# Odd halves in pairs of steps, wide scores in piece order, second expert scaled by ScalarE in the first half

## The edit

Odd halves issue their scores in pairs of steps, as even halves do, and their outputs in pairs. The scores of odd step i now lie in banks 0 to 2 (even i) or 3 to 5 (odd i), and the transposes of a step go to the same banks after the exponentials have read them. Two wide score tiles of 640 or 768 columns share three banks, so the middle bank holds the end of the first expert and the beginning of the second; the four pieces are issued in the order (second, 0 to 256), (first, 0 to 512), (second, 256 to end), (first, 512 to end), and the last waits for the first by a semaphore. The hidden groups are placed two, one, two, one, two. probT gets a second buffer. In the first half, from step 2 on, VectorE makes the factor of the second expert, and ScalarE applies it.

```diff
+def odd(h):
+
+    return h % 2 == 1
+
+
 def pt_bank(h, m, k):
 
     if h == 0:
         return (7, 5)[k]
+    if odd(h):
+        return 3 * (m % 2) + k
     if paired(h):
         return (4 + m % 2, 2 * (m % 2))[k]
     return 4 + k
@@ -77,12 +85,12 @@
 
 def probT_block(h, m, j):
 
-    return (m % 2 * STEPS if paired(h) else 0) + j
+    return (m % 2 * (STEPS if paired(h) else 2 * NC) if h > 0 else 0) + j
 
 
 def o_cols(h, m):
 
-    lo = m % 2 * P if paired(h) else 0
+    lo = m % 2 * P if h > 0 else 0
     return slice(lo, lo + P)
 
 
@@ -111,18 +119,12 @@
     if i < FT and paired(hh + 1):
         return (7, 6, 4, 7, 4, 7, 7, 3)[i]
     if i < FT and hh != LAST:
-        return 6 if i == 1 else 7
+        return (7, 6, 7, 7, 6, 7, 7, 6)[i]
     return RING[i % 3] if hh == LAST else RING[i - FT]
 
 
 def r_bank(h, t):
     return (4, 5, 6)[t]
-
-
...
+            if not odd(h):
+                return bank[:, 2 * (i % 2) + e, :]
+            base = 3 * (i % 2)
             if qt_of(h, i) < 4:
-                lo = 2 * (i % 2) + e
-                return bank[:, lo, :]
-            return bank[:, 2 * e:2 * e + 2, :].rearrange("p a x -> p (a x)")
+                return bank[:, base + e, :]
+            return bank[:, base:base + 3, :].rearrange("p a x -> p (a x)")[:, e * S:(e + 1) * S]
 
...
+            def scale_second(m):
+
+                w = width(0, m)
+                act.wait_ge(factor_ready, m - SPLIT + 1)
+                a.activation(prob[:, m % 2, w:2 * w], prob[:, m % 2, w:2 * w], ACT.Copy,
+                             scale=factor[:, m:m + 1]).then_inc(prob_scaled_a, 1)
+
...
+            def odd_attention(h):
+
+                exponentials(h, 0)
+                exponentials(h, 1)
+                relu(h - 1, 0)
+                relu(h - 1, 1)
+                transposed(h, 0)
+                square(h - 1, 0)
+                relu(h - 1, 2)
+                transposed(h, 1)
+                square(h - 1, 1)
+                square(h - 1, 2)
+                exponentials(h, 2)
+                exponentials(h, 3)
+                relu(h - 1, 3)
+                relu(h - 1, 4)
+                transposed(h, 2)
+                square(h - 1, 3)
+                relu(h - 1, 5)
+                transposed(h, 3)
+                square(h - 1, 4)
+                square(h - 1, 5)
+                exponentials(h, 4)
+                exponentials(h, 5)
+                relu(h - 1, 6)
+                relu(h - 1, 7)
+                transposed(h, 4)
+                transposed(h, 5)
+                square(h - 1, 6)
+                square(h - 1, 7)
 
...
+                if h == 0 and m >= SPLIT:
+                    d.tensor_tensor(factor[:, m:m + 1], rinv[:, 2 * m + 1:2 * m + 2],
+                                    gate[:, m // QM, 2 * (m % QM) + 1:2 * (m % QM) + 2], ALU.mult).then_inc(factor_ready, 1)
+                for e in range(1 if h == 0 and m >= SPLIT else 2):
                     d.tensor_scalar(prob[:, m % 2, e * w:(e + 1) * w], prob[:, m % 2, e * w:(e + 1) * w],
                                     rinv[:, 2 * m + e:2 * m + e + 1], gate[:, m // QM, 2 * (m % QM) + e:2 * (m % QM) + e + 1],
                                     ALU.mult, ALU.mult).then_inc(prob_scaled, 1)
 
...
                 if h == 0 and i == 0:
                     pe.wait_ge(first_evicted, 4 * HC)
-                elif i >= 1 and (h == 0 or qt >= 4):
+                elif i >= 1 and h == 0:
                     pe.wait_ge(prob_ready, h * TILES + 2 * i)
+                elif i == 1 and odd(h):
+                    pe.wait_ge(r_ready, (h - 1) * HC + 1)
+                elif i >= 2 and odd(h):
+                    pe.wait_ge(pt_ready, parts_until(h, i - 1))
                 elif i >= 2:
                     pe.wait_ge(prob_ready, h * TILES + 2 * i - 2)
-                for lo in range(0, w, 512):
-                    hi = min(w, lo + 512)
-                    for e in range(2):
-                        rows = slice(HD * e, HD * e + HD)
-                        x = mm(scores(h, i, e)[:, lo:hi], qk_sb[rows, m, q0:w], qk_sb[rows, QM + m, lo:hi],
-                               stop=not masked_by_pe(h, i) or hi != w)
-                        if not masked_by_pe(h, i) and hi == w:
-                            x.then_inc(score_psum, 1)
+                pieces = [(1, 0, 256), (0, 0, 512), (1, 256, w), (0, 512, w)] if w > 512 else [(0, 0, w), (1, 0, w)]
+                for e, lo, hi in pieces:
+                    rows = slice(HD * e, HD * e + HD)
+                    if lo == 512:
+                        pe.wait_ge(part_psum, h // 2 * 2 * QM + i - QM + 1)
+                    x = mm(scores(h, i, e)[:, lo:hi], qk_sb[rows, m, q0:w], qk_sb[rows, QM + m, lo:hi],
+                           stop=not masked_by_pe(h, i) or hi != w)
+                    if not masked_by_pe(h, i) and hi == w:
+                        x.then_inc(score_psum, 1)
+                    if w > 512 and (e, lo) == (1, 0):
+                        x.then_inc(part_psum, 1)
...
             def transposes(h, m):
 
-                pe.wait_ge(prob_scaled, h * TILES + 2 * m + 2)
+                if h > 0:
+                    pe.wait_ge(prob_scaled, h * TILES - (STEPS - SPLIT) + 2 * m + 2)
+                else:
+                    pe.wait_ge(prob_scaled, min(m, SPLIT) + m + (2 if m < SPLIT else 1))
+                    if m >= SPLIT:
+                        pe.wait_ge(prob_scaled_a, m - SPLIT + 1)
                 if h == 0 and m == 2 * QM:
                     pe.wait_ge(state_sum, NC - 1)
                 for k, (j, nj) in enumerate(parts(h, m)):
@@ -1127,25 +1158,11 @@
                     if paired(h):
                         if k == 0 and m in (2, 4):
                             pe.wait_ge(relu_ready, (h - 1) * FT + m + 1)
-                    elif k == 0 and m >= 1:
+                    elif k == 0 and m >= 1 and h == 0:
                         pe.wait_ge(pt_ready, K)
-                    if k == 2 and m >= 1:
-                        pe.wait_ge(oT_ready, h * STEPS + m)
                     for jj in range(nj):
                         x = tr(bank[:, pt_bank(h, m, k), jj * P:(jj + 1) * P], prob[:, m % 2, (j + jj) * P:(j + jj + 1) * P])
                     x.then_inc(pt_psum, 1)
-
...
-            def attention_step(h, i, fill):
-                if i < STEPS:
-                    score_step(h, i)
-                for q in fill_a(i)[0] if fill else ():
-                    mix(h - 1, q)
-                if 2 <= i < STEPS + 2:
-                    output(h, i - 2)
-                for q in fill_a(i)[1] if fill else ():
-                    mix(h - 1, q)
-                if 1 <= i <= STEPS:
-                    transposes(h, i - 1)
 
             def attention_pair(h, p):
 
@@ -1165,6 +1182,43 @@
                     else:
                         output(h, m - 2)
 
+            def group(hh, m):
+
+                for q in range(KT * m, KT * (m + 1)):
+                    mix(hh, q)
+
+            def odd_attention(h):
+
+                score_step(h, 0)
+                score_step(h, 1)
+                group(h - 1, 0)
+                group(h - 1, 1)
+                transposes(h, 0)
+                group(h - 1, 2)
+                transposes(h, 1)
+                score_step(h, 2)
+                score_step(h, 3)
+                output(h, 0)
+                output(h, 1)
+                group(h - 1, 3)
+                group(h - 1, 4)
+                transposes(h, 2)
+                group(h - 1, 5)
+                transposes(h, 3)
+                score_step(h, 4)
+                score_step(h, 5)
+                output(h, 2)
+                output(h, 3)
+                group(h - 1, 6)
+                group(h - 1, 7)
+                transposes(h, 4)
+                transposes(h, 5)
+
+            def last_outputs(h):
+
+                output(h, STEPS - 2)
+                output(h, STEPS - 1)
+
```

More of the change, by code:

```diff
@@ L39 @@
 STEPS = HC * QM
+SPLIT = QM
 TILES = 2 * STEPS
@@ L119, in r_bank @@
     return (4, 5, 6)[t]
-def fill_a(i):
-    groups = {0: ((), ()), 1: ((0, 1), ()), 2: ((), (2,)), 3: ((), (3,)), 4: ((), (4,)), 5: ((), (5,)), 6: ((6,), (7,))}[i]
-    return tuple([q for g in place for q in range(KT * g, KT * (g + 1))] for place in groups)
 def fill_b(s, k):
@@ L189, in build @@
         rinv = sb("rinv", [P, TILES])
+        factor = sb("factor", [P, STEPS])
         oT_sb = sb("oT_sb", [P, QM, TOK])
@@ L198, in build @@
         out_sb = sb("out_sb", [P, 2, F])
-        shared = sb("shared", [P, 6 * S])
+        shared = sb("shared", [P, 8 * S])
         prob = shared[:, 0:4 * S].rearrange("p (a x) -> p a x", a=2)
-        probT = shared[:, 4 * S:6 * S]
+        probT = shared[:, 4 * S:8 * S]
         x2 = shared[:, 0:KT * (TOK + 1)].rearrange("p (t x) -> p t x", t=KT)
@@ L227, in build @@
         score_masked = sem("score_masked")
-        prob_scaled = sem("prob_scaled")
+        prob_scaled, part_psum = sem("prob_scaled"), sem("part_psum")
```

(65 more changed lines are left out.)

## The program it belongs to

```python
def reference(**kwargs):
    attn_out = _attn_ref(**attn_kwargs)           # a linear attention, step by step over 768 tokens
    B, H, S, D = attn_out.shape                   # 4, 8, 768, 48
    x = np.ascontiguousarray(attn_out.transpose(0, 2, 1, 3)).reshape(B, S, H * D)
    x = _moe_ref(x=x, **moe_kwargs)
    return _moe2_ref(x=x, **moe2_kwargs)
...
# in _moe_ref, for each of E = 4 experts, Hd = 64
    q = x @ wq[e]
    k = x @ wk[e]
    v = x @ wv[e]
    scores = scale * (q @ k.transpose(0, 2, 1))
    causal = np.triu(np.ones((S, S), dtype=bool), 1)
    scores = np.where(causal, -1000000000.0, scores)
    scores = scores - scores.max(-1, keepdims=True)
    a = np.exp(scores)
    a /= a.sum(-1, keepdims=True) + 1e-09
    ye = a @ v @ wo[e]
    # out += gate weight of the token's two best experts * ye
...
# in _moe2_ref
    k = np.maximum(xk @ w_k, 0.0)                 # 384 -> 1024
    v = k * k @ w_v                               # 1024 -> 384
    r = 1.0 / (1.0 + np.exp(-(xr @ w_r)))
    return (r * v).astype(np.float32)
```

## Where the time went without the edit

| what | before |
|---|---|
| time, median of 3 | 681.75 us (681.61 to 681.83) |
| profiled execution, its time | 681.72 us |
| profiled execution, its span | 680.0 us |
| PE busy | 667.8 us (98%) |
| DVE busy | 389.6 us (57%) |
| ACT busy | 322.1 us (47%) |
| chain that ended last, by engine | PE 94%, DVE 3%, POOL 1%, issue 1% |
| granted TensorE clock | 9 tenths or more in all 40 slices |
| VectorE in one 640-wide step of an odd half: mask, two maxima, one copy of the output, two scalings | 0.43, 1.56, 0.28, 1.14 us |
| the same in a 768-wide step | 0.43, 1.82, 0.28, 1.27 us |
| ScalarE in a 640-wide and in a 768-wide step: one exponential | 0.80 us, 0.90 us |

### Profiler output for the unedited kernel

One profiled execution on the slowest core, in us unless ns is written; L12 is line 12 of the kernel. 1 busy time (PEld: TensorE's weight loads), 2 busy tenths in 40 slices (PEclk: granted clock), 3 DMA queues, 4 the chain that ended last, 5 costly groups with the idle time before them and its releaser, 6 DMA issues.

```text
span 680.0 us, 12287 instructions
## 1 busy us (share of the span) xinstructions
PE 667.8 (98%) x4800; PEld 445.7 (66%) x4800; DVE 389.6 (57%) x771; ACT 322.1 (47%) x805; POOL 155.9 (23%) x200
## 2 busy tenths in 40 slices
PE   7998999999999999999999999999999999999998
PEld 7876656676667665676666666676666666566554
DVE  6989986392856476546574819647387224561200
ACT  2457556423662166722665236662267223663340
POOL 7664710061204420027010712005320000000000
PEclk9999999999999999999999999999999999999999
DMA  9997600005300170000800052000000000000000
GB/s 241 305 351 204 182 0 1 1 12 147 117 1 1 63 211 2 1 1 25 249 2 0 13 154 109 1 0 2 36 1 0 1 25 13 0 1 13 24 0 35
DMA packets 36921, 43.35 MB, mean 64 GB/s; under 512 B 2560, under 2 KB 27264, under 8 KB 36608
## 3 DMA queue, kind: packets, MB, share of 16 engines
q1 hardware_dynamic: 36864, 42.57, 21.0%
HBM read 37.84 MB, written 4.72 MB: 63 GB/s over the span
## 4 chain that ended last, share of the span: by engine, by line
PE 94%; DVE 3%; POOL 1%; issue 1%; ACT 0%; DVEq 0%; POOLq 0%
PE bank L1028 82%; PE bank L1032 6%; PE bank L1224 3%; PE bank L1220 3%; DVE idec L730 1%; DVE shared L778 1%; DVE att L818 1%; DVE nmax L764 0%; POOL rk_sb L390 0%; ACT shared L494 0%; DVE dec L722 0%; ACT ktok L563 0%; POOL rk_sb L388 0%; POOL state L362 0%; DVE state L839 0%
## 5 line engine op out<-in xcount | busy, mean ns | idle before, releaser
L1028 PE MATMUL bank<-wv_sb,k_sb 128*128 128x384 f32 x384 | 139.4, 497 | 0.0
L1028 PE MATMUL bank<-xk_sb,wk_sb 128*128 128x384 f32 x384 | 133.8, 494 | 0.0
L1028 PEld LDWEIGHTS bank<-xk_sb,wk_sb 128*128 128x128 f32 x384 | 69.7, 190 | 45.1 <-issue 4.5
L1028 PEld LDWEIGHTS bank<-wv_sb,k_sb 128*128 128x128 f32 x384 | 67.5, 190 | 38.8 <-issue 3.7
L730 DVE RECIPROCAL idec<-dec 112x260 f32<-112x260 f32 x48 | 82.8, 1754 | 0.6
L421 POOL TENSOR_TENSOR state<-state,carry 112x512 f32<-112x512 f32 x20 | 25.9, 1295 | 247.3 <-DVE state L837 130.9
L494 ACT ACTIVATE shared<-bank,nmax 128x128 f32<-128x128 f32 (+5 forms) x96 | 59.8, 629 | 35.8 <-DVE nmax L764 35.5
L1028 PE MATMUL bank<-xT_sb,wqk_sb 128*128 128x384 f32 (+1 forms) x240 | 64.1, 424 | 0.6 <-ACT xT_sb L569 0.6
L751 DVE TENSOR_TENSOR out_sb<-bank,sg_sb 128x384 f32<-128x384 f32 x24 | 13.3, 556 | 87.6 <-PE bank L1028 87.3
L551 ACT ACTIVATE att<-ident,bonus 128x128 f32<-128x128 f32 x192 | 58.1, 391 | 10.3 <-DVE bonus L738 10.3
L764 DVE TENSOR_REDUCE nmax<-bank 128x1 f32<-128x128 f32 (+5 forms) x96 | 55.4, 619 | 10.1 <-PE bank L1028 8.9
(11 more groups left out here) (91 smaller groups left out, 908.8 us busy)
## 6 DMA issues: line engine op xcount, KB each, us to landing
rk_sb<-in_rk SPq DMA_DIRECT2D x24, 384.0 KB, 6.6
v_sb<-in_v SPq DMA_DIRECT2D x24, 256.0 KB, 6.8
w_sb<-in_wT SPq DMA_DIRECT2D x24, 227.5 KB, 4.9
r_sb<-in_rT SPq DMA_DIRECT2D x24, 224.0 KB, 5.0
k_sb<-in_kT SPq DMA_DIRECT2D x24, 224.0 KB, 5.8
out<-out_sb SPq DMA_DIRECT2D x24, 192.0 KB, 1.9
wk_sb<-in_w_k SPq DMA_DIRECT2D x1, 1536.0 KB, 10.4
wv_sb<-in_w_v SPq DMA_DIRECT2D x1, 1536.0 KB, 15.1
```

Source lines behind the costliest of these rows:

```text
L1028: return nc.tensor.matmul(out, lhsT, rhs, start=start, stop=stop)
```

## Measured

New time over old: 0.9918, so faster.

The changed kernel takes 675.88 us (median of 4 runs, 675.65 to 676.60), against 681.68 us for the kernel before on the same chip (681.27 to 681.83). The ratio is 0.9918, 95% interval 0.9900 to 0.9935: it is faster by 5.8 us, or 0.8%.

What follows compares the result with a forecast made beforehand. The prediction took TensorE, busy for 98% of the span, to bound the kernel where the change acts. It summed 681.75 - 4.3 (fewer switches) - 0.8 (first-half scaling) = 676.6 us, range 673.8 to 681.2.

Steps and rivals of the forecast that it cites:

- The step that TensorE bounds the odd halves: Odd halves: TensorE busy 98% of the span, groups without gaps, so gains come only from switches between product kinds and waits.
- The first alternative: Odd-half group heads: the remainder is the semaphore wait's price, 0.07 to 0.19 us each; 64 more waits add 4.5 to 12 us.
- The step that sized the switches: Odd halves: pairing joins scores twice, outputs three times, hidden groups twice, transposes once; 1.07 us each, 4.3 in four.
- The step on the first half: First half: ScalarE shortens TensorE's 2.0 us wait for VectorE's scaling, but its own queue is full; gain counted 0.8 us.
- The step that there would be no new wait in the odd halves: Odd halves: VectorE work of 6.2 us fits TensorE's 7.3 (768-wide: 6.8 against 7.9), margin near 1 us.
- The danger: Wide scores: each pair lasts as long as its longer piece, 0.44 us a step, sixteen times 7.0 us, ending at 683.6.

## Review

### Why the prediction was right, and which of its terms were not

The forecast was 676.6 us, range 673.8 to 681.2, faster with a chance of 0.82; the kernel took 675.88 us. It rested on two terms, 4.3 us gained by fewer switches between kinds of product and 0.8 by moving part of the scaling in the first half from VectorE to ScalarE, and it named one danger. The first term held in its mechanism and was too small, the second had the wrong sign.

**The main cause of the outcome is that TensorE changes the shape of its products less often.** Scores use 64 rows, outputs 64 columns, and transposes and hidden products the whole array. Working odd halves in pairs takes 8 such changes out of each odd half, at 0.18 us each on average: 1.43, 1.44, 1.45 and 1.41 us in the four, 5.73 us of the stretch from the first scores of half 1 to the end. Putting 16 of them back, by issuing outputs between the scores of a pair, with the same columns, banks and waits, cost 2.74 us there, 0.17 each, and took the kernel from 675.88 to 678.86 us. The Trainium skill (TensorEngine Tiling (Array Packing), Key Properties) says that a change of tiling mode drains TensorE, and a change of the tile alone does not. The traces agree that the change costs, with 0.18 us for one; what TensorE does in that time they do not show.

**The step that TensorE bounds the odd halves, so that only switches could gain, was right.** PE is 98% busy in both profiles and has no idle stretch in an odd half. The first alternative was that the time at the head of each group was the price of its semaphore wait: 64 more waits that were long satisfied, on hidden products of the odd halves, left the stretch from half 1 on at 582.19 us, against 582.25.

**The step that sized the switches was mis-sized: 1.07 us per odd half, 4.3 in all, measured 1.44 and 5.7.** I gave each kind of group a cost of its own: scores 0.19, outputs 0.15, transposes 0.10, a hidden group 0.07. For scores and outputs together that came out well. In half 3, read from start to start, score steps 2 to 5 shrank from 5.55 to 5.14 us (0.41; I had 0.38), and six outputs from 7.46 to 7.00 (0.46; I had 0.45). The hidden groups 2 to 7 shrank by 0.37, from 12.21 to 11.84, where I had 0.14, and the transposes by 0.21, from 7.02 to 6.81, where I had 0.10 and had it for the two steps that are joined (4 and 5), which gained 0.01. The cost belongs to the boundary and not to the group. A hidden group between two groups of transposes pays nothing at either end, so that moving group 2 and group 5 there freed them and the transposes ahead of them, though no two of the same kind were joined. When hidden products were moved in between the transposes, six more changes of that kind in each odd half, the stretches concerned took 2.91 and 6.69 us, against 2.90 and 6.69.

**The step on the first half was wrong in sign.** I took 0.8 us from TensorE's wait for VectorE's scaling, with the remark that ScalarE's queue is full. That remark was the whole matter. The wait shrank only from 2.0 to 1.8 us, another of 0.27 us vanished, and TensorE waited 1.07 us for ScalarE's copies of the step-4 transposes, which the scaling had pushed back. With this part alone put on the kernel before, it took 682.46 us against 681.60, and 50.69 us from the first scores to half 1 against 50.03. That the forecast came so close is therefore partly luck: the two errors, 1.4 us too little in the odd halves and 1.4 too much in the first, cancel almost wholly. The remaining 0.7 us is the part ahead of the first scores, whose code is the same and which was 0.69 us shorter in the profile after.

**The step that there would be no new wait in the odd halves held.** VectorE had to finish two masks, four maxima, two copies and two scalings in the time of an output pair and two hidden groups, and I reckoned with a margin near 1 us, 6.2 us of VectorE work in a 640-wide pair and 6.8 in a 768-wide one. The durations that I named add up to 5.7 and 6.3 us only (two short operations on 1/sum are not among them); in the trace VectorE takes 5.79 us (265.44 to 271.23) and 6.46 us (278.10 to 284.56) and is done 1.03 and 1.00 us before the transposes start. The margin was right.

**The danger, unequal pieces of the wide scores that no longer run side by side, at 7.0 us, did not come.** A pair of 640-wide steps took 2.36 us, less than twice the 1.28 of before. Even with the pieces of each expert put next to each other the whole kernel lost 0.73 us from half 1 on, 0.05 per wide step, where overlap of neighbours only would cost 0.44.

### What to carry to other kernels

Where TensorE is busy all the time, count the places where products that use part of the array (64 rows or 64 columns) meet a product of another shape, and group the work so that there are fewer; each is worth 0.17 to 0.18 us here. Kinds that use the whole array can be mixed without that cost, but check what a moved product delays: here it pushed back a copy on ScalarE and cost 0.10 us in each odd half, with no idle time shown on TensorE. Before work is moved to an engine with a low total busy share, look at its queue in that stretch: what stands behind the moved work, and who waits for that. Cut the span at starts that both traces share before comparing medians: when the scaling was given back to VectorE, first scores that started 0.61 us later hid that the first half had become 0.63 us shorter.

### What the runs showed of the hardware

- A change into or out of scores (64 rows) or outputs (64 columns) costs 0.18 us on average (1.44 us for the 8 taken out of an odd half), and so does one between the two: with outputs issued between the scores every added change was of that kind (0.35 us for two).
- A change between 128x128 transposes and 128x384 products costs nothing that can be read (2.91 against 2.90 us, and 6.69 against 6.69, with two more of them in each).
- A satisfied semaphore wait on a matmul costs nothing that can be read (64 of them: 582.19 against 582.25 us).
- The two 64-row halves of the array run side by side almost regardless of the order in which their products are issued (0.05 us per wide step). With one expert's pieces issued behind the other's, its 512-wide product still started 0.52 us ahead of a 384-wide one that was issued before it (264.60 against 265.12 us).
- A short wait on TensorE can be missing from its idle time: a score step that started 0.06 us after the copy it needs took 0.10 us longer, and the profile shows no idle time before it.
